# Two sets of matmuls at the beginning of each half move from a run of six into the middle of the next fill

## The chip, the cores and the metric

One core of a Trainium2 chip (trn2) runs the kernel. The metric is device time in microseconds of one execution. The profile is of one such execution, taken by the hardware profiler; its times are counted from the span's start.

## What is computed

A position-dependent causal convolution of seven taps (weights by a softmax over the taps, eight heads) makes one vector of 192 numbers for each of 16384 tokens. A two-layer gated network then works on these vectors; it is where nearly all of TensorE's time goes.

```python
w = weight_gen - np.max(weight_gen, axis=-1, keepdims=True)
w = np.exp(w)
w = w / (np.sum(w, axis=-1, keepdims=True) + 1e-09)
...
out = np.einsum('bshk,bskhg->bshg', w, x_unf)        # x: 16384 x 192
...
h = x @ w_in                                         # 192 -> 2048
relu6 = np.clip(h + 3.0, 0.0, 6.0)
g = h * relu6 / 6.0
return (g @ w_out).astype(np.float32)                # 2048 -> 192
```

## The kernel before

**Tiles.** The 16384 tokens are worked in 32 halves of 512 tokens, two halves to a pair (`PAIRS` is 16). In a half, the hidden width of 2048 is cut into 16 tiles of 128. Two neighbouring tiles make a duo, so a half has 8 duos. In the code `d` counts duos through a pair (16 of them) and `d % HALF_DUOS` is the duo's place in its half, 0 to 7; I call that place 0 to 7 of the half.

**Precision.** Each float32 factor is split into a high and a low part in float32r, and a product is made of the high part with both and the low part with the high one. This makes several passes over the same tile.

**Two halves of the array.** All matmuls use 64 rows of the array. One stream uses rows 0 to 63 (upper), the other rows 64 to 127 (lower), and both run at the same time. I call the two streams lanes. In a fill, lines 708 and 719 are issued for the upper lane and 709 and 720 for the lower one, in turn.

**Fill.** The first matrix product of a duo's two tiles goes into two PSUM banks named `work`. `fill_first` (L708, L709) makes five passes, each a matmul of 512 columns in each lane, the last of 256; `fill_second` (L719, L720) makes five more with the lanes' tiles exchanged, so that both tiles have had both row halves. There are four banks, so the banks of a duo are used again two duos later.

**From a filled bank to the second product.** ScalarE computes relu (L444), VectorE multiplies with the clipped value in place (L545), ScalarE copies to `g_hi` (L449) and VectorE makes `g_lo`, the remainder (L550). When `g_lo` of a tile is ready, the bank is free and the tile can be multiplied.

**Sets.** `multiply` makes the second matrix product: for a tile it adds to four PSUM banks named `sums`. A set is one tile, one of the two row halves (`part`) and two of the four banks (`group`): two matmuls of 384 columns with `g_hi` (L741), one in each lane, and two of 192 columns with `g_lo` (L744). A tile takes four sets, a half 64. `odd_first` says which lane takes the even banks; it changes from one call of `multiply` to the next, and each call waits on the semaphore `turned`, which says that the call before is through.

**The order.** `duo` writes TensorE's order out by hand: `fill_first`, some sets, `fill_second`, some sets. Which sets stand where is told by `parts_after`. Nearly everywhere four sets stand after each fill. At a half's end the last tile must be finished, and the sums must be read out (L474, L573) before the next half's first sets can begin. So place 1 has two sets after its second fill, and place 2 has four after its first fill and six after its second: the second part of the half's tiles 0 and 1, and the first part of tile 2. The next fill, place 3's first, waits in `bank_free` for `g_lo` of tile 3.

**Loop.** The first and the last pair are written out; the 14 between are a loop, whose body begins with place 3 of a half. So its back edge lies right behind six sets. The other engines have programs of their own, and DMAs are issued from SyncE's queue; none of them is touched by the change.

Of the kernel before, what the change touches and what calls it, by code (L numbers as in the profile page):

```python
# [49 lines left out]
HALF_DUOS = TILES // 2  # L50
FIRST_DUO = 2
# [17 lines left out]
SPLIT_TAP = 6  # L69


TRANSPOSE_DUO = 6
TRANSPOSE_PARTS = 2


def slot(m):

    return (m // TILES) % 2, m % TILES


def in_first_round(q):

    return isinstance(q, int) and q == 0


def bank_of(q, m):

    return (m if in_first_round(q) and m < 2 * TRANSPOSE_DUO else m + 2) % BANKS


def parts_after_transposes(d, second_fill):

    return {(6, 0): [(10, 0)], (6, 1): [(10, 1), (11, 0)], (7, 0): [(11, 1)], (7, 1): [(12, 0)]}[d, second_fill]


def parts_after(d, second_fill):

    h = d % HALF_DUOS
    before, recent, new = 2 * d - 4, 2 * d - 3, 2 * d - 2
    if second_fill:  # L100
        return {1: [(recent, 1)], 2: [(before, 1), (recent, 1), (new, 0)]}.get(h, [(recent, 1), (new, 0)])
    return {2: [(before, 0), (recent, 0)]}.get(h, [(before, 1), (recent, 0)])


def turns_before(q, d, second_fill):

    ended = (d > HALF_DUOS + 1) + (d > DUOS + 1)
    transposes = 0 if in_first_round(q) and d < TRANSPOSE_DUO else TRANSPOSE_PARTS
    return 1 + 2 * (DUOS - 1) * q + 2 * (d - FIRST_DUO) + second_fill - ended + transposes


def skipped(m, last):

    return last and m >= ROUND
# [12 lines left out]
def inputs_split(q, half):  # L127

    return 3 * (2 * q + half + 1)
# [77 lines left out]
def turned_pair(t):  # L207

    return t.work_all[:, 0:2 * N]
# [227 lines left out]
def scalar_program(nc, act, dram, t, s):  # L437
# [19 lines left out]
    def x_hi_first(half, bank_pair, bank_b):  # L457
        if half == 1:
            act.wait_ge(s.transposed, TRANSPOSE_PARTS)
        nc.scalar.copy(by_rows_a(t.xt_a[:, half, 0, :]), banks_a(bank_pair)).then_inc(s.xt_hi_ready, 1)  # L460
        for odd in range(2):
            nc.scalar.copy(by_rows_b(block_b(t, half, odd, odd)), bank_b(t, odd)).then_inc(s.xt_hi_ready, 1)
# [14 lines left out]
    def duo(q, d, first=False, more=True, last=False):  # L477
# [4 lines left out]
        if skipped(2 * d, last):  # L482
            return
        if first and d == TRANSPOSE_DUO:
            x_hi_first(1, turned_pair(t), turned_b)
# [41 lines left out]
def vector_program(nc, dve, t, s):  # L527
# [48 lines left out]
    def duo(q, d, first=False, more=True, last=False):  # L576
# [4 lines left out]
        if skipped(2 * d, last):  # L581
            return
        if first and d == TRANSPOSE_DUO:
            x_lo_first(1, turned_pair(t), turned_b)
# [69 lines left out]
def tensor_program(nc, pe, t, s):  # L654
# [28 lines left out]
    def products(q, m, r):  # L683

        half, j = slot(m)
        bank = t.work[bank_of(q, m)]
        rows = ROWS[r]
        cols = slice(j * P, (j + 1) * P)
        hi_b = bank.rearrange("p (i o c) -> p i o c", o=2, c=P)[:, :, r, :]
        return [(bank[:], t.w_in[rows, 0, 0, cols], t.xt_a[rows, half, 0, :]),  # L690
                (bank[:], t.w_in[rows, 0, 0, cols], t.xt_a[rows, half, 1, :]),
                (bank[:], t.w_in[rows, 1, 0, cols], t.xt_a[rows, half, 0, :]),
                (bank[:], t.w_in[rows, 0, 1, cols], t.xt_b[rows, half, :]),
                (hi_b, t.w_in[rows, 1, 1, cols], block_b(t, half, r, r))]
# [6 lines left out]
    def fill_first(q, d, last=False):  # L701

        if skipped(2 * d, last):
            return
        if d % HALF_DUOS == 0:
            pe.wait_ge(s.xt_lo_ready, inputs_split(q, d // HALF_DUOS))
        for i, (upper, lower) in enumerate(zip(products(q, 2 * d, 0), products(q, 2 * d + 1, 1))):
            nc.tensor.matmul(*upper, start=(i == 0), stop=False)  # L708
            ins = nc.tensor.matmul(*lower, start=(i == 0), stop=False)  # L709
        ins.then_inc(s.filled_first, 1)  # L710

    def fill_second(q, d, last=False):

        if skipped(2 * d, last):
            return
        pe.wait_ge(s.filled_first, duos_filled(q, d))
        both = list(zip(products(q, 2 * d + 1, 0), products(q, 2 * d, 1)))
        for i, (upper, lower) in enumerate(both):
            ins_upper = nc.tensor.matmul(*upper, start=False, stop=(i == len(both) - 1))  # L719
            ins_lower = nc.tensor.matmul(*lower, start=False, stop=(i == len(both) - 1))  # L720
        ins_upper.then_inc(s.filled[1], 1)
        ins_lower.then_inc(s.filled[0], 1)

    def multiply(q, tiles, odd_first, turns, first=False, by_sets=False):


        if turns is not None:
            pe.wait_ge(s.turned, turns)
        order = [(m, part, group) for m, part in tiles for group in range(2)]
        if by_sets:  # L730
            order = sorted(order, key=lambda o: o[2])
        for i, (m, part, group) in enumerate(order):
            j = slot(m)[1]
            if part == 0 and group == 0:
                pe.wait_ge(s.g_lo_ready, tiles_done(q, m))
            sets = [(n, ROWS[(n + odd_first) % 2]) for n in (2 * group, 2 * group + 1)]
            last_part = j == TILES - 1 and part == 1
            for n, rows in sets:
                if j == 0 and part == 0 and not first:
                    pe.wait_ge(s.out_staged, GT * 2 * q + GT * (m // TILES - 1) + n + 1)  # L740
                nc.tensor.matmul(t.sums[n][:, 0:2 * D], t.g_hi[rows, m % G_SLOTS, n * P:(n + 1) * P],  # L741
                                 t.w_out[rows, j, :], start=(j == 0 and part == 0), stop=False)
            for n, rows in sets:
                ins = nc.tensor.matmul(t.sums[n][:, D:2 * D], t.g_lo[rows, m % G_SLOTS, n * P:(n + 1) * P],  # L744
                                       t.w_out[rows, j, 0:D], start=False, stop=last_part)
            if last_part:
                ins.then_inc(s.sums_ready, 1)
            elif i == len(order) - 1:
                ins.then_inc(s.turned, 1)

    def duo(q, d, last=False):
        bank_free(q, 2 * d - 3, last)
        fill_first(q, d, last)
        starts = d % HALF_DUOS == FIRST_DUO
        multiply(q, parts_after(d, 0), 1, None if starts else turns_before(q, d, 0), by_sets=starts)
        fill_second(q, d, last)
        multiply(q, parts_after(d, 1), 0, turns_before(q, d, 1))

    def first_fill(d):

        waits = [(s.xt_hi_ready, 1), (s.w_in_lo, 1), (s.xt_lo_ready, 1), (s.xt_lo_ready, 3), None]
        passes = [0, 2, 1, 3, 4]
        both = list(zip(products(0, 2 * d, 0), products(0, 2 * d + 1, 1)))
        for i, wait in zip(passes, waits):
            if wait is not None and d == 0:
                pe.wait_ge(*wait)
            nc.tensor.matmul(*both[i][0], start=(i == 0), stop=False)
            ins = nc.tensor.matmul(*both[i][1], start=(i == 0), stop=False)  # L768
        ins.then_inc(s.filled_first, 1)

    pe.wait_ge(s.ident_ready, 1)
# [9 lines left out]
    first_fill(1)  # L781
    fill_second(0, 1)
    pe.wait_ge(s.w_out_lo, 1)
    multiply(0, [(0, 0)], 1, None, first=True)
    multiply(0, [(1, 0)], 1, 1)
    pe.wait_ge(s.w_in_lo, 2)
    bank_free(0, 1)
    fill_first(0, FIRST_DUO)
    fill_second(0, FIRST_DUO)
    multiply(0, parts_after(FIRST_DUO, 1), 0, 2)  # L790

    for d in range(FIRST_DUO + 1, FIRST_DUO + 1 + DUOS):
        for g in range(1, GROUPS):
            if slot(2 * d)[1] == g * EARLY and d < HALF_DUOS:
                pe.wait_ge(s.w_in_lo, g + 1)
            if d == 2 * g + 1:
                pe.wait_ge(s.w_out_lo, g + 1)
        if d == TRANSPOSE_DUO:
            bank_free(0, 2 * d - 3)
            pe.wait_ge(s.attn_ready, attended(0, 1))  # L800
            transpose_half(0)
            multiply(0, parts_after(d, 0), 1, turns_before(0, d, 0) - TRANSPOSE_PARTS)
            transpose_half(1)
            multiply(0, [(2 * d - 3, 1)], 0, turns_before(0, d, 1) - TRANSPOSE_PARTS)
        if d in (TRANSPOSE_DUO, TRANSPOSE_DUO + 1):
            if d == TRANSPOSE_DUO:
                bank_free(0, 2 * d - 1)
            else:
                pe.wait_ge(s.xt_lo_ready, inputs_split(0, 1))
            fill_first(0, d)  # L810
            multiply(0, parts_after_transposes(d, 0), 1, turns_before(0, d, 0))
            fill_second(0, d)
            multiply(0, parts_after_transposes(d, 1), 0, turns_before(0, d, 1))
        else:
            duo(0, d)
# [143 lines left out]
```

## Time and profile before

| what | value |
|---|---|
| median of 3 runs | 1167.03 us (1166.53 to 1169.72) |
| the profiled execution's own time | 1167.52 us |
| its span, first to last instruction | 1165.7 us |
| outside the span | 1.8 us |
| mean granted TensorE clock | 0.996 |
| TensorE matmuls busy | 1148.3 us, 99% of the span |
| VectorE, GpSimd, ScalarE busy | 68%, 67%, 57% |

The busy share of TensorE counts time in which at least one lane has a matmul under way. The starts of matmuls are recorded; their ends are modelled, so lengths of matmuls overlap and the distance between two starts is the better measure of pace.

### The profile page before, as it was taken

What the parts mean: (1) busy time and instruction counts of PE and PEld (TensorE: products, weight loads), DVE (VectorE), ACT (ScalarE), POOL (GpSimd) and SP (SyncE); (2) the same over time, 40 slices, a digit from 0 to 9 for tenths busy, and PEclk for the clock granted to TensorE, in tenths of its full rate; (3) what the DMA queues carried; (4) which work ended last, traced back from release to release, by engine and by line L of the source; (5) the groups of instructions that cost most, each with busy time, mean ns of one, the idle gap of its engine ahead of it and who ended that gap; (6) DMA issues with size and microseconds to landing.
All of it is one profiled execution on the core that took longest, in us unless ns stands there. A gap on an engine that the chain in (4) does not pass through costs nothing.

```text
span 1165.7 us, 33881 instructions
## 1 busy us (share of the span) xinstructions
PE 1148.3 (99%) x13504; PEld 1137.2 (98%) x13504; DVE 788.0 (68%) x1419; ACT 665.2 (57%) x1273; POOL 784.6 (67%) x530
## 2 busy tenths in 40 slices
PE   7899999999999999999999999999999999999997
PEld 5899999999999999999999999999999999999997
DVE  6976666667757677666676766667676676666664
ACT  3555555655656555555655656556556555565554
POOL 5985977678675787757777576786757877576000
PEclk9999999999999999999999999999999999999999
DMA  9013031311303132031311213122031310211100
GB/s 234 12 42 98 29 83 27 96 41 46 76 14 96 41 83 53 23 73 41 96 41 41 69 27 96 41 57 71 22 82 41 89 48 25 62 41 41 42 15 15
DMA packets 57833, 65.97 MB, mean 57 GB/s; under 512 B 8399, under 2 KB 50895, under 8 KB 55883
## 3 DMA queue, kind: packets, MB, share of 16 engines
q1 hardware_dynamic: 57803, 65.55, 21.7%
q8 instruction: 21, 0.34, 0.1%
q14 instruction: 9, 0.07, 0.0%
HBM read 41.14 MB, written 24.38 MB: 56 GB/s over the span
## 4 chain that ended last, share of the span: by engine, by line
PE 95%; DVE 2%; DMA 2%; SPq 1%; ACT 0%; issue 0%; DVEq 0%; ACTq 0%
PE sums L741 44%; PE work L708 13%; PE work L719 13%; PE work L720 12%; PE work L709 12%; DMA w_out_raw<-moe_w_out_dram 2%; PE sums L744 1%; DVE w_out L615 1%; DVE g_lo L550 1%; DVE work L545 0%; ACT g_hi L449 0%; SPq L279 0%; DVE w_in L609 0%; SPq L271 0%; SPq L277 0%
## 5 line engine op out<-in xcount | busy, mean ns | idle before, releaser
L741 PE MATMUL sums<-w_out,g_hi 64*128 64x384 f32 x4096 | 661.0, 352 | 2.0 <-DVE g_lo L550 1.5
L744 PE MATMUL sums<-w_out,g_lo 64*128 64x192 f32 x4096 | 612.9, 248 | 1.1 <-issue 1.1
L741 PEld LDWEIGHTS sums<-w_out,g_hi 64*128 64x128 f32 x4096 | 553.0, 184 | 6.3 <-issue 2.7
L744 PEld LDWEIGHTS sums<-w_out,g_lo 64*128 64x128 f32 x4096 | 558.4, 187 | 0.0
L545 DVE SCALAR_TENSOR_TENSOR work<-relu,work 128x512 f32<-128x512 f32 x512 | 331.2, 692 | 312.7 <-ACT relu L444 310.7
L444 ACT ACTIVATE relu<-work 128x512 f32<-128x512 f32 x512 | 279.3, 601 | 330.6 <-PE work L720 330.1
L449 ACT CAST g_hi<-work 128x512 fp32r<-128x512 f32 x512 | 300.8, 588 | 81.3 <-DVE work L545 78.8
L550 DVE TENSOR_TENSOR g_lo<-work,g_hi 128x512 fp32r<-128x512 f32 x512 | 330.1, 687 | 14.4
L252 POOL TENSOR_TENSOR pool_acc<-pool_acc,pool_prod 128x768 f32<-128x768 f32 x155 | 286.6, 1849 | 0.0
L250 POOL TENSOR_TENSOR pool_prod<-x_in,w_soft 128x768 f32<-128x768 f32 x150 | 232.8, 1552 | 0.2
L708 PE MATMUL work<-xt_a,w_in 64*128 64x512 f32 x762 | 226.4, 403 | 3.7 <-DVE g_lo L550 2.2
L719 PE MATMUL work<-xt_a,w_in 64*128 64x512 f32 x768 | 229.4, 404 | 0.2
L720 PE MATMUL work<-xt_a,w_in 64*128 64x512 f32 x768 | 229.6, 404 | 0.0
L709 PE MATMUL work<-xt_a,w_in 64*128 64x512 f32 x762 | 226.6, 403 | 0.0
L387 POOL TENSOR_TENSOR xt_a<-stage,xt_a 128x512 fp32r<-128x512 f32 x30 | 38.6, 1288 | 186.6 <-ACT xt_b L455 186.6
L720 PE MATMUL work<-xt_b,w_in 64*128 64x512 f32 (+1 forms) x512 | 130.4, 333 | 0.0
L719 PE MATMUL work<-xt_b,w_in 64*128 64x512 f32 (+1 forms) x512 | 130.3, 333 | 0.0
L709 PE MATMUL work<-xt_b,w_in 64*128 64x512 f32 x508 | 129.0, 333 | 0.0
L708 PE MATMUL work<-xt_b,w_in 64*128 64x512 f32 x508 | 129.0, 333 | 0.0
L708 PEld LDWEIGHTS work<-xt_a,w_in 64*128 64x128 f32 x762 | 121.9, 185 | 4.5 <-DVE g_lo L550 2.4
L719 PEld LDWEIGHTS work<-xt_a,w_in 64*128 64x128 f32 x768 | 123.6, 186 | 1.9 <-PE work L768 1.0
L720 PEld LDWEIGHTS work<-xt_a,w_in 64*128 64x128 f32 x768 | 123.6, 186 | 0.3
(61 smaller groups left out, 1006.2 us busy)
## 6 DMA issues: line engine op xcount, KB each, us to landing
x_in<-x_dram SPq DMA_DIRECT2D x60, 336.0 KB, 5.7
turned_dram<-stage SPq DMA_DIRECT2D x30, 384.0 KB, 2.4
out_dram<-x_first SPq DMA_DIRECT2D x120, 96.0 KB, 1.8
stage<-turned_dram SPq DMA_DIRECT2D x120, 64.0 KB, 1.9
stage<-turned_dram SPq DMA_DIRECT2D x120, 32.0 KB, 1.8
w_raw<-weight_gen_dram SPq DMA_DIRECT2D x60, 56.0 KB, 5.3
w_out_raw<-moe_w_out_dram SPq DMA_DIRECT2D x1, 1152.0 KB, 18.4
x_first<-x_dram SPq DMA_DIRECT2D x2, 384.0 KB, 5.4
```

The lines of the kernel that those rows point to most:

```text
L250: eng.tensor_tensor(prod[k % 3], x_tap(x, half, k), w_tap(t, half, k), ALU.mult).then_inc(step, 1)
L252: eng.tensor_tensor(acc, acc, prod[(k - 1) % 3], ALU.add).then_inc(step, 1)
L444: nc.scalar.activation(t.relu[:, m % 2, :], t.work[bank_of(q, m)][:], ACT.Relu, bias=3.0).then_inc(s.relu_ready, 1)
L449: nc.scalar.copy(t.g_hi[:, m % G_SLOTS, :], t.work[bank_of(q, m)][:]).then_inc(s.g_hi_ready, 1)
L545: nc.vector.scalar_tensor_tensor(bank[:], t.relu[:, m % 2, :], 6.0, bank[:], ALU.min, ALU.mult).then_inc(s.gated, 1)
L550: nc.vector.tensor_tensor(t.g_lo[:, m % G_SLOTS, :], t.work[bank_of(q, m)][:], f32(t.g_hi[:, m % G_SLOTS, :]), ALU.subtract).then_inc(s.g_ ...
L708: nc.tensor.matmul(*upper, start=(i == 0), stop=False)
L709: ins = nc.tensor.matmul(*lower, start=(i == 0), stop=False)
L719: ins_upper = nc.tensor.matmul(*upper, start=False, stop=(i == len(both) - 1))
L720: ins_lower = nc.tensor.matmul(*lower, start=False, stop=(i == len(both) - 1))
L741: nc.tensor.matmul(t.sums[n][:, 0:2 * D], t.g_hi[rows, m % G_SLOTS, n * P:(n + 1) * P], t.w_out[rows, j, :], start=(j == 0 and part == 0), ...
L744: ins = nc.tensor.matmul(t.sums[n][:, D:2 * D], t.g_lo[rows, m % G_SLOTS, n * P:(n + 1) * P], t.w_out[rows, j, 0:D], start=False, stop=las ...
```

## The change

Two of the six sets, the first part of tile 2 of a half, leave the run behind place 2's second fill. They are now issued inside place 3's first fill, after its second pass (`LATE_AFTER = 2`), so that the fill is two passes, two sets, three passes. `parts_after` now lists sets and not parts, since a part is no longer whole in every list; `both` writes out the two groups of one. The call of `multiply` with four sets no longer adds to `turned` (`ends=False`), the one inside the fill does, so the count stays what it was. The flag `by_sets` goes, with its order written out instead.

```diff
+LATE_DUO, LATE_AFTER = 3, 2
...
+def both(m, part):
+    return [(m, part, 0), (m, part, 1)]
...
     if second_fill:
-        return {1: [(recent, 1)], 2: [(before, 1), (recent, 1), (new, 0)]}.get(h, [(recent, 1), (new, 0)])
-    return {2: [(before, 0), (recent, 0)]}.get(h, [(before, 1), (recent, 0)])
+        parts = {1: both(recent, 1), 2: both(before, 1) + both(recent, 1)}
+        return parts.get(h, both(recent, 1) + both(new, 0))
+    parts = {2: [(before, 0, 0), (recent, 0, 0), (before, 0, 1), (recent, 0, 1)]}
+    return parts.get(h, both(before, 1) + both(recent, 0))
...
         for i, (upper, lower) in enumerate(zip(products(q, 2 * d, 0), products(q, 2 * d + 1, 1))):
+            if i == LATE_AFTER and d % HALF_DUOS == LATE_DUO:
+                multiply(q, both(2 * d - 4, 0), 0, None)
             nc.tensor.matmul(*upper, start=(i == 0), stop=False)
             ins = nc.tensor.matmul(*lower, start=(i == 0), stop=False)
...
-    def multiply(q, tiles, odd_first, turns, first=False, by_sets=False):
+    def multiply(q, order, odd_first, turns, first=False, ends=True):
...
-            elif i == len(order) - 1:
+            elif ends and i == len(order) - 1:
                 ins.then_inc(s.turned, 1)
...
-        multiply(q, parts_after(d, 1), 0, turns_before(q, d, 1))
+        multiply(q, parts_after(d, 1), 0, turns_before(q, d, 1), ends=d % HALF_DUOS != LATE_DUO - 1)
```

On TensorE, in the written-out first pair between places 2 and 3 of its second half, the rows from the end of the run's third set on were these before (L741 and L744 are sets, L708 and L709 the fill; a wait stands in brackets):

```order
L741 MATMUL sums<-w_out,g_hi 128x384 x2
L744 MATMUL sums<-w_out,g_lo 128x192 x2
L741 MATMUL sums<-w_out,g_hi 128x384 [waits g_lo_ready]
L741 MATMUL sums<-w_out,g_hi 128x384
L744 MATMUL sums<-w_out,g_lo 128x192 x2
L741 MATMUL sums<-w_out,g_hi 128x384 x2
L744 MATMUL sums<-w_out,g_lo 128x192 x2
L708 MATMUL work<-xt_a,w_in 128x512 [waits g_lo_ready]
L709 MATMUL work<-xt_a,w_in 128x512
L708 MATMUL work<-xt_a,w_in 128x512
L709 MATMUL work<-xt_a,w_in 128x512
```

At the same place they are now these (the lines are ten to thirteen further down: L751 and L754 are sets, L721 and L722 the fill):

```order
L751 MATMUL sums<-w_out,g_hi 128x384 x2
L754 MATMUL sums<-w_out,g_lo 128x192 x2
L721 MATMUL work<-xt_a,w_in 128x512 [waits g_lo_ready]
L722 MATMUL work<-xt_a,w_in 128x512
L721 MATMUL work<-xt_a,w_in 128x512
L722 MATMUL work<-xt_a,w_in 128x512
L751 MATMUL sums<-w_out,g_hi 128x384 [waits g_lo_ready]
L751 MATMUL sums<-w_out,g_hi 128x384
L754 MATMUL sums<-w_out,g_lo 128x192 x2
L751 MATMUL sums<-w_out,g_hi 128x384 x2
L754 MATMUL sums<-w_out,g_lo 128x192 x2
L721 MATMUL work<-xt_a,w_in 128x512
```

The fill's wait for `g_lo` of tile 3 now stands behind four sets and not six, and the sets of tile 2 split the fill. At the loop's back edge TensorE's rows were these before:

```order
L741 MATMUL sums<-w_out,g_hi 128x384 x2
L744 MATMUL sums<-w_out,g_lo 128x192 x2
L816 UNCONDITIONAL_BRANCH
L816 BRANCH_PREFETCH_HINT
L816 ISA
L708 MATMUL work<-xt_a,w_in 128x512 [waits g_lo_ready]
L709 MATMUL work<-xt_a,w_in 128x512
```

They are now these; the two sets have passed over the back edge to the beginning of the body, with one register operation that works out what they wait for:

```order
L754 MATMUL sums<-w_out,g_lo 128x192 x2
L826 UNCONDITIONAL_BRANCH
L826 BRANCH_PREFETCH_HINT
L826 ISA
L721 MATMUL work<-xt_a,w_in 128x512 [waits g_lo_ready]
L722 MATMUL work<-xt_a,w_in 128x512
L721 MATMUL work<-xt_a,w_in 128x512
L722 MATMUL work<-xt_a,w_in 128x512
L745 REGISTER_ALU
L751 MATMUL sums<-w_out,g_hi 128x384 [waits g_lo_ready]
```

Nothing else moved: the rest of TensorE's rows, and those of the other engines, stand as before.

## Rows read from the trace of the kernel before

**Rows 1.** The page: busy time, share of the span, instructions of each engine.
```profile
PE 1148.3 (99%) x13504; PEld 1137.2 (98%) x13504; DVE 788.0 (68%) x1419; ACT 665.2 (57%) x1273; POOL 784.6 (67%) x530
```
**Rows 2.** Groups by line and shape, whole span: busy, mean ns | idle before, releaser.
```profile
L741 PE MATMUL sums<-w_out,g_hi 64*128 64x384 f32 x4096 | 661.0, 352 | 2.0 <-DVE g_lo L550 1.5 <-PE sums L744 0.3
...
L708 PE MATMUL work<-xt_a,w_in 64*128 64x512 f32 x762 | 226.4, 403 | 3.7 <-DVE g_lo L550 2.2 <-DVE w_in L609 1.5
```
**Rows 3.** Timeline of TensorE, mid-kernel: start, length; first matmuls of three fills.
```profile
604.02 0.42 PE L720 MATMUL work<-xt_a,w_in 64*128 64x512 f32 x1
...
604.11 0.42 PE L719 MATMUL work<-xt_a,w_in 64*128 64x512 f32 x1
...
610.64 0.42 PE L709 MATMUL work<-xt_a,w_in 64*128 64x512 f32 x1
```
**Rows 4.** The same timeline: place 3's first fill, 26 halves apart.
```profile
107.52 0.42 PE L709 MATMUL work<-xt_a,w_in 64*128 64x512 f32 x1
...
1025.49 0.42 PE L709 MATMUL work<-xt_a,w_in 64*128 64x512 f32 x1
```
**Rows 5.** The same timeline, first pair: first matmuls of fills, each pair two fills apart.
```profile
35.48 0.41 PE L719 MATMUL work<-xt_a,w_in 64*128 64x512 f32 x1
...
39.83 0.41 PE L719 MATMUL work<-xt_a,w_in 64*128 64x512 f32 x1
...
61.36 0.41 PE L719 MATMUL work<-xt_a,w_in 64*128 64x512 f32 x1
61.37 0.41 PE L720 MATMUL work<-xt_a,w_in 64*128 64x512 f32 x1
...
65.70 0.41 PE L719 MATMUL work<-xt_a,w_in 64*128 64x512 f32 x1
```
**Rows 6.** Groups by line and shape, TensorE, window 57.60 to 67.20.
```profile
L719 PE MATMUL work<-xt_a,w_in 64*128 64x512 f32 x9 | 2.6, 397 | 0.0
```
**Rows 7.** The same, window 566.5 to 601.8.
```profile
L719 PE MATMUL work<-xt_a,w_in 64*128 64x512 f32 x24 | 7.1, 402 | 0.0
```
**Rows 8.** Busy time in windows; the third last number is the granted clock.
```profile
57.60:67.20 9.60, 9.60 (x116) 9.04 (x114) 5.95 (x10) 4.58 (x9) 9.52 (x6) 1.00 0.01 2
566.51:601.81 35.30, 35.30 (x419) 35.30 (x418) 24.83 (x47) 20.89 (x41) 22.75 (x17) 1.00 0.32 79
```
**Rows 9.** Timeline of TensorE: fills around two runs of six sets.
```profile
69.49 0.41 PE L720 MATMUL work<-xt_a,w_in 64*128 64x512 f32 x1
...
72.23 0.41 PE L709 MATMUL work<-xt_a,w_in 64*128 64x512 f32 x1
...
74.42 0.42 PE L720 MATMUL work<-xt_a,w_in 64*128 64x512 f32 x1
...
76.63 0.42 PE L709 MATMUL work<-xt_a,w_in 64*128 64x512 f32 x1
...
1058.00 0.41 PE L720 MATMUL work<-xt_a,w_in 64*128 64x512 f32 x1
...
1060.73 0.41 PE L709 MATMUL work<-xt_a,w_in 64*128 64x512 f32 x1
...
1062.92 0.42 PE L720 MATMUL work<-xt_a,w_in 64*128 64x512 f32 x1
```
**Rows 10.** Timelines of VectorE and of weight loads, one half's places 2 and 3.
```profile
597.19 1.15 DVE L573 SCALAR_TENSOR_TENSOR x_first<-sums,x_first 128x192 f32<-128x192 f32 x4 [0.95 <-ACT x_first L474]
...
598.36 0.27 PEld L741 LDWEIGHTS sums<-w_out,g_hi 64*128 64x128 f32 x2
...
599.70 1.29 DVE L550 TENSOR_TENSOR g_lo<-work,g_hi 128x512 fp32r<-128x512 f32 x2
...
601.15 0.27 PEld L741 LDWEIGHTS sums<-w_out,g_hi 64*128 64x128 f32 x2
```
**Rows 11.** Timeline of TensorE, two waits of the first pair, idle time in brackets.
```profile
32.55 0.45 PE L741 MATMUL sums<-w_out,g_hi 64*128 64x384 f32 x2 [0.70 <-DVE g_lo L550]
...
52.12 0.50 PE L708 MATMUL work<-xt_a,w_in 64*128 64x512 f32 x1 [2.20 <-DVE g_lo L550]
```

More of the change, by code:

```diff
@@ L88, in bank_of @@
     return (m if in_first_round(q) and m < 2 * TRANSPOSE_DUO else m + 2) % BANKS
+def both(m, part):
+    return [(m, part, 0), (m, part, 1)]
 def parts_after_transposes(d, second_fill):
-    return {(6, 0): [(10, 0)], (6, 1): [(10, 1), (11, 0)], (7, 0): [(11, 1)], (7, 1): [(12, 0)]}[d, second_fill]
+    return {(6, 0): both(10, 0), (6, 1): both(10, 1) + both(11, 0), (7, 0): both(11, 1),
+            (7, 1): both(12, 0)}[d, second_fill]
 def parts_after(d, second_fill):
@@ L716, in fill_second @@
         pe.wait_ge(s.filled_first, duos_filled(q, d))
[L717 to L720, printed above, removed]
+        passes = list(zip(products(q, 2 * d + 1, 0), products(q, 2 * d, 1)))
+        for i, (upper, lower) in enumerate(passes):
+            ins_upper = nc.tensor.matmul(*upper, start=False, stop=(i == len(passes) - 1))
+            ins_lower = nc.tensor.matmul(*lower, start=False, stop=(i == len(passes) - 1))
         ins_upper.then_inc(s.filled[1], 1)
         ins_lower.then_inc(s.filled[0], 1)
-    def multiply(q, tiles, odd_first, turns, first=False, by_sets=False):
+    def multiply(q, order, odd_first, turns, first=False, ends=True):
         if turns is not None:
             pe.wait_ge(s.turned, turns)
-        order = [(m, part, group) for m, part in tiles for group in range(2)]
-        if by_sets:
-            order = sorted(order, key=lambda o: o[2])
         for i, (m, part, group) in enumerate(order):
@@ L754, in duo @@
         starts = d % HALF_DUOS == FIRST_DUO
-        multiply(q, parts_after(d, 0), 1, None if starts else turns_before(q, d, 0), by_sets=starts)
+        multiply(q, parts_after(d, 0), 1, None if starts else turns_before(q, d, 0))
         fill_second(q, d, last)
-        multiply(q, parts_after(d, 1), 0, turns_before(q, d, 1))
+        multiply(q, parts_after(d, 1), 0, turns_before(q, d, 1), ends=d % HALF_DUOS != LATE_DUO - 1)
     def first_fill(d):
@@ L762, in first_fill @@
         passes = [0, 2, 1, 3, 4]
-        both = list(zip(products(0, 2 * d, 0), products(0, 2 * d + 1, 1)))
+        pairs = list(zip(products(0, 2 * d, 0), products(0, 2 * d + 1, 1)))
         for i, wait in zip(passes, waits):
@@ L766, in first_fill @@
                 pe.wait_ge(*wait)
-            nc.tensor.matmul(*both[i][0], start=(i == 0), stop=False)
-            ins = nc.tensor.matmul(*both[i][1], start=(i == 0), stop=False)
+            nc.tensor.matmul(*pairs[i][0], start=(i == 0), stop=False)
+            ins = nc.tensor.matmul(*pairs[i][1], start=(i == 0), stop=False)
         ins.then_inc(s.filled_first, 1)
@@ L783, in tensor_program @@
     pe.wait_ge(s.w_out_lo, 1)
-    multiply(0, [(0, 0)], 1, None, first=True)
-    multiply(0, [(1, 0)], 1, 1)
+    multiply(0, both(0, 0), 1, None, first=True)
+    multiply(0, both(1, 0), 1, 1)
     pe.wait_ge(s.w_in_lo, 2)
@@ L789, in tensor_program @@
     fill_second(0, FIRST_DUO)
-    multiply(0, parts_after(FIRST_DUO, 1), 0, 2)
+    multiply(0, parts_after(FIRST_DUO, 1), 0, 2, ends=False)
     for d in range(FIRST_DUO + 1, FIRST_DUO + 1 + DUOS):
@@ L803, in tensor_program @@
             transpose_half(1)
-            multiply(0, [(2 * d - 3, 1)], 0, turns_before(0, d, 1) - TRANSPOSE_PARTS)
+            multiply(0, both(2 * d - 3, 1), 0, turns_before(0, d, 1) - TRANSPOSE_PARTS)
         if d in (TRANSPOSE_DUO, TRANSPOSE_DUO + 1):
```

## The prediction, made before the changed kernel was run

> **What bounds the kernel now.** I read the page first: TensorE is busy for 99% of the span, the others for two thirds at most [rows 1]. So only two things can move the time: TensorE's few waits, and the pace at which it works when it doesn't wait. The groups by line say how much the waits are: the sets' first matmuls saw 2.0 us of idle time in the whole run, the fills' first 3.7 us, with the waits for `g_lo` at 1.5 and 2.2 [rows 2]. All of it is less than 0.6% of the time, and the two longest pieces, 0.70 and 2.20 us, lie in the first pair [rows 11]. The reader is to see that the run of six sets makes nobody wait in the body of the kernel.
>
> Then I read the pace from the starts of the fills in the timeline. I call a fill and the four sets behind it a step. In the middle of the kernel three steps take 610.64 - 604.02 = 6.62 us, 2.207 each [rows 3]. In the first pair two steps take 39.83 - 35.48 = 4.35 us and two others 65.70 - 61.36 = 4.34 us, 2.1725 each [rows 5]. The work of a step is the same, and nothing waits in either. So TensorE has **two paces**, 1.6% apart. The granted clock is 1.00, the level of 2.4 GHz, in a window of either kind [rows 8], and even the modelled length of a fill's matmul differs, 397 ns against 402 [rows 6, 7]. The slow pace rules nearly everywhere: 26 halves from 107.52 to 1025.49 us are 35.307 us each [rows 4], which is 16 x 2.207 (a half is 16 fills and 64 sets, whatever their order).
>
> What ends the quick pace? In the first pair it holds through all fills from 35.48 to 69.49 us, with runs of two and four sets. The fill at 69.49 with the first unbroken run of six behind it still takes 2.74 us, which is 2.17 and two sets at 0.57; the step after the run takes 2.19, and the next, from 74.42 to 76.63, 2.21 [rows 9]. The run of six in the very first half, which did no harm, was broken after its fourth set by 0.70 us of idle time [rows 11]. Much later the quick pace comes back for one fill, at 1058.00, presumably after a late read-out; that fill and its six sets take 2.73, and the step behind them again 2.19 [rows 9]. Both times the quick pace met a whole run of six it was gone behind it, and never behind a run of four. At the slow pace the upper lane starts 0.09 us behind the lower [rows 3], at the quick one 0.01 us ahead [rows 5], but I have no proof that the lead matters. I can't say what in TensorE holds the pace; the argument is that six sets in a row end it and standstills bring it back.
>
> **The change part by part.**
>
> *The run becomes four sets.* If six in a row is what ends the quick pace, the quick pace found in the first pair can go on. Gain in a half: 35.307 - 16 x 2.1725 = 0.547 us. There are 32 halves; the first is quick already, and I leave out the last two, where a late start and the end mix the paces. 29 x 0.547 = 15.9 us. The bounds are 0 (the pace stays slow) and 32 x 0.57 = 18 us.
>
> *The sets inside the fill.* No matmul is added. The fill is entered once more from sets and left once more for sets, 32 times. No row shows a split fill. Lower bound: no cost, since sixteen fills and 64 sets make up a half exactly (16 x 2.207 = 35.31 us), though one fill there has two sets behind it and one has six: where the sets stand cost nothing. Upper bound, the dearest beginning of a set in the rows: 0.45 us for its first matmul after a standstill [rows 11] against a mean of 0.352 [rows 2], 0.10 x 32 = 3.1 us. I take 0, since the split fill never stands still, and keep 3.1 for the range.
>
> *The wait for tile 3 comes two sets earlier.* In a typical half VectorE ends `g_lo` of tile 3 at 599.70 + 1.29 = 600.99 us. The weights that now follow the fourth set, those of the fifth, are loaded at 601.15 [rows 10]; the fill's will be due there: 0.16 us in hand. How much does the handing over take? VectorE's last read-out ended at 597.19 + 1.15 = 598.34, and the weight load that waits for it, the second of two, began at 598.36 + 0.27 - 0.18 = 598.45, in its usual rhythm [rows 10]. So 0.11 us is enough, and 0.05 remains. At the quick pace TensorE comes two steps, 0.07 us, earlier to this place: the wait may cost 0.02 us a half, 0.6 in all. Behind it on TensorE stands everything, but ScalarE and VectorE have the two sets' time more for the tiles that follow. The two sets' own wait, for tile 2, is over by then, as the fill has waited for tile 3.
>
> *In the first half* the 0.70 us before the moved sets [rows 11] becomes a wait of the fill, and 0.57 us of sets now come after it rather than during it. The wait of 2.20 us at 52.12 [rows 11] is for VectorE's `g_lo`, and takes this up: 0, or 0.6 if it doesn't.
>
> *The semaphore `turned`* is now raised inside the fill, and the next call waits for it three passes later, about 0.6 us by a pass of 0.23: no idle time. The loop's back edge comes before the wait rather than between the sets and the wait. No DMA and no queue of SyncE or GpSimd is passed.
>
> *Sum.* 1167.52 (the profiled execution's own time, span and 1.8 around it) - 15.9 = 1151.6 us; the median of the runs is 0.5 lower than that execution, so 1151.1 for a median. I say 1151.5.
>
> [...]
>
> **The rivals.**
>
> *The pace stays slow (same, 1167).* The split fill may itself end the quick pace: four sets, two passes, two sets, three passes, four sets is nearly as dense in sets as the run of six, with only two passes to recover in. Once slow, nothing in the body brings the quick pace back: in 26 halves nothing did [rows 4]. Then only the price of the split is left, 0 to 3.1 us: 1167.0 to 1170, most likely 1167.3. For it speaks that two cases are few; against it that the passes stand exactly where the run was cut.
>
> *The pace is quick for part of the time (faster, 1155 to 1164).* One lane may stay quick and the other not, or some half's late read-out may switch it. Half of the gain is 1159.
>
> *The earlier wait binds (slower, 1171).* If handing over takes longer before a fill than before a set, place 3 stands still in every half. It decides from 0.16 us on; at 0.28 each of 31 halves loses 0.12, 3.7 us, with the pace slow: 1171. Against it: the handover at 598.45 with 0.11, and that a standstill may bring the quick pace back and so pay for itself.
>
> **How the numbers follow.** Quick throughout 0.40, quick in part 0.12, the same 0.40, slower 0.08. A change under 0.3% (3.5 us) can't be told from none here. The first case gives the time, 1151.5 (its own range 1149.5 to 1154.5, from 18 us of gain to 0.6 of waits, 0.6 at the start and 1.8 of a dearer split). Since the second-largest case is the same time as before, the range must reach it: 1149.5 to 1169, which leaves out the slower case and the dearer half of the bound on the split.
>
> **What would show it.** Right: steps of 2.17 us in the middle of the kernel, halves of 34.8 us, and upper and lower lanes close together or at any rate no change of pace behind place 3. The split shows as the fill's second and third passes with two sets of 0.57 us between. If the split ends the quick pace, the steps turn to 2.21 behind the first split fill of the second half, near 75 us. If the wait binds, idle time stands before the fill's line in the groups by line, ended by `g_lo`, some 0.1 us x 31. The prediction is wrong if steps stay at 2.207 although no run of six is left: then the run's length wasn't what ended the quick pace, or the split does the same.

## The result, and the profile after

The changed kernel takes **1151.04 us** (median of 4 runs, 1150.68 to 1154.23) against 1167.52 (4 runs, 1166.53 to 1169.72) on the same chip: a ratio of 0.986, 95% interval 0.9842 to 0.9877. The prediction was 1151.5. The profiled execution happens to be the longest of the four (1154.23, span 1152.4).

TensorE is as full as before; its line of the page, against [rows 1], has 12.2 us less:

```profile
PE 1136.1 (99%) x13504; PEld 1120.3 (97%) x13504; DVE 786.6 (68%) x1419; ACT 665.7 (58%) x1273; POOL 784.8 (68%) x530
```

The waits are small as before. The groups by line and shape (busy, mean ns of one | idle time before, with what ended it) answer to [rows 2]: 0.8 us before the sets' first matmuls, 3.9 before the fills'.

```profile
L751 PE MATMUL sums<-w_out,g_hi 64*128 64x384 f32 x4096 | 667.5, 351 | 0.8 <-PE sums L754 0.3 <-DVE g_lo L561 0.2
...
L721 PE MATMUL work<-xt_a,w_in 64*128 64x512 f32 x762 | 228.2, 399 | 3.9 <-DVE g_lo L561 2.2 <-DVE w_in L620 1.7
```

So the gain is one of pace. The timeline of TensorE (start, length) in the middle of the kernel, and place 3's first fill 28 halves apart, answer to [rows 3, 4]:

```profile
73.15 0.42 PE L722 MATMUL work<-xt_a,w_in 64*128 64x512 f32 x1
...
604.68 0.41 PE L722 MATMUL work<-xt_a,w_in 64*128 64x512 f32 x1
...
611.20 0.41 PE L733 MATMUL work<-xt_a,w_in 64*128 64x512 f32 x1
...
1048.13 0.41 PE L722 MATMUL work<-xt_a,w_in 64*128 64x512 f32 x1
```

Three steps take 6.52 us, 2.173 each, and a half 974.98 / 28 = 34.82 us instead of 35.307. The granted clock (third last number of a window) is 1.00, as in [rows 8]; this half is one of the shortest:

```profile
630.18:664.95 34.77, 34.77 (x419) 34.77 (x418) 24.80 (x47) 20.88 (x41) 22.80 (x17) 1.00 0.32 79
```

**Where the 13.3 us between the two spans lie.** From place 3 at 72.23 us to place 3 at 1060.73 [rows 9] the kernel before took 988.50 us; the same 28 halves now take 974.98: 13.52 won. What comes behind these halves is 0.70 us shorter, and the start is 0.92 later in this execution (73.15 against 72.23). The late start is the clock's: shortly behind TensorE's wait of 2.21 us for `g_lo`, which ends at 51.80, the granted clock was 0.50, the level of 1.2 GHz, for 3.41 us.

```profile
52.79:56.20 3.41, 3.41 (x24) 2.97 (x23) 0.94 (x3) 0.00 (x0) 3.41 (x3) 0.50 0.00 0
```

From that fill to the one two on, TensorE took 57.25 - 51.80 = 5.45 us. Before it took 56.01 - 52.12 = 3.89, at a clock of 1.00 behind the same wait. No run here shows that the change brings this on: of the twelve test kernels' traces, some have a stretch at 0.50 near there and some have none.

**The split fill itself** is the most telling place. This is place 3's first fill in one half, L722 the lower lane, L721 the upper:

```profile
595.41 0.41 PE L722 MATMUL work<-xt_a,w_in 64*128 64x512 f32 x1
...
595.50 0.42 PE L721 MATMUL work<-xt_a,w_in 64*128 64x512 f32 x1
595.66 0.39 PE L722 MATMUL work<-xt_a,w_in 64*128 64x512 f32 x1
595.76 0.39 PE L721 MATMUL work<-xt_a,w_in 64*128 64x512 f32 x1
595.89 0.44 PE L751 MATMUL sums<-w_out,g_hi 64*128 64x384 f32 x2
...
598.16 0.41 PE L733 MATMUL work<-xt_a,w_in 64*128 64x512 f32 x1
...
598.26 0.41 PE L732 MATMUL work<-xt_a,w_in 64*128 64x512 f32 x1
598.41 0.39 PE L733 MATMUL work<-xt_a,w_in 64*128 64x512 f32 x1
598.51 0.39 PE L732 MATMUL work<-xt_a,w_in 64*128 64x512 f32 x1
```

The reader is to see two things. Between the passes there are now sets, from 595.89 on. And the upper lane comes to this fill at the slow pace (first pass 0.42 us long, the next 0.26 behind it), the lower one at the quick (0.41, 0.25). One fill later both are quick (0.41, 0.25), with the upper lane 0.10 us behind the lower, so its lag is no mark of the slow pace. The lanes have each a pace of their own, and no run longer than four stood ahead of this place. That did not fit my reasons, and the experiments went after it.

### The profile page after: what moved, and what is told of

Its sections match the earlier page's. It is cut to its first block, busy times and chain, and to the rows that moved or that the text cites. A ratio compares the mean times of both kernels' runs of the same rounds, so it can differ in the third digit from the quotient of the medians.

```text
span 1152.4 us, 33881 instructions
## 1 busy us (share of the span) xinstructions
PE 1136.1 (99%) x13504; PEld 1120.3 (97%) x13504; DVE 786.6 (68%) x1419; ACT 665.7 (58%) x1273; POOL 784.8 (68%) x530
## 4 chain that ended last, share of the span: by engine, by line
PE 95%; POOL 2%; DVE 2%; DMA 0%; ACT 0%; SPq 0%; issue 0%; DVEq 0%; POOLq 0%; ACTq 0%
PE sums L751 42%; PE work L722 12%; PE work L733 12%; PE work L721 12%; PE work L732 11%; PE sums L754 6%; POOL pool_acc L263 1%; POOL pool_prod L261 1%; DVE stage L644 1%; DMA x_first<-x_dram 0%; DVE g_lo L561 0%; POOL pool_acc L254 0%; DVE w_out L626 0%; DVE work L556 0%; ACT g_hi L460 0%
## 5 line engine op out<-in xcount | busy, mean ns | idle before, releaser
L751 PE MATMUL sums<-w_out,g_hi 64*128 64x384 f32 x4096 | 667.5, 351 | 0.8 <-PE sums L754 0.3
L754 PE MATMUL sums<-w_out,g_lo 64*128 64x192 f32 x4096 | 614.0, 247 | 0.6 <-issue 0.6
L751 PEld LDWEIGHTS sums<-w_out,g_hi 64*128 64x128 f32 x4096 | 549.1, 184 | 5.5 <-issue 1.8
L754 PEld LDWEIGHTS sums<-w_out,g_lo 64*128 64x128 f32 x4096 | 549.3, 187 | 0.1
L721 PE MATMUL work<-xt_a,w_in 64*128 64x512 f32 x762 | 228.2, 399 | 3.9 <-DVE g_lo L561 2.2
L722 PE MATMUL work<-xt_a,w_in 64*128 64x512 f32 x762 | 228.7, 399 | 0.0
L722 PE MATMUL work<-xt_b,w_in 64*128 64x512 f32 x508 | 127.8, 331 | 0.0
L721 PE MATMUL work<-xt_b,w_in 64*128 64x512 f32 x508 | 127.7, 331 | 0.0
L721 PEld LDWEIGHTS work<-xt_a,w_in 64*128 64x128 f32 x762 | 121.9, 185 | 4.6 <-DVE g_lo L561 2.4
```

## The experiments

**Theory one** is the prediction's: an unbroken run of more than four sets ends the quick pace, and without one it lasts. **Theory two**: the split is what works; two sets inside a fill bring a slow lane back to the quick pace. **Theory three**: the fill's wait for tile 3, two sets earlier than before, resets the pace in each half. Lines of the experiments' kernels differ by a few from those of the change. Each kernel is timed against the one before on the same chip. In the first passes of a fill, 0.42 us is the slow pace and 0.41 the quick one.

**Five sets and one.**

```diff
-        parts = {1: both(recent, 1), 2: both(before, 1) + both(recent, 1)}
+        parts = {1: both(recent, 1), 2: both(before, 1) + both(recent, 1) + [(new, 0, 0)]}
...
-                multiply(q, both(2 * d - 4, 0), 0, None)
+                multiply(q, [(2 * d - 4, 0, 1)], 0, None)
```

> Five sets stand in a row behind place 2's second fill and one stands inside place 3's first fill. Theory one (a run of more than four sets in a row ends the quick pace): 1167 us, halves of 35.3 us. If it takes six to end it: 1151 and halves of 34.8. Theory two (the split of the fill keeps the quick pace, the run's length is nothing): 1151, as the fill is still split. Theory three (the fill's wait, which comes earlier, resets the pace in each half): the wait comes one set earlier than before and not two, so it is seldom met; 1160 to 1167.

Measured: 1166.07 us, ratio 0.9992 (0.9982 to 1.0001). The gain is gone. The fills from place 3 on:

```profile
600.96 0.42 PE L722 MATMUL work<-xt_a,w_in 64*128 64x512 f32 x1
...
603.42 0.41 PE L733 MATMUL work<-xt_a,w_in 64*128 64x512 f32 x1
...
605.61 0.42 PE L722 MATMUL work<-xt_a,w_in 64*128 64x512 f32 x1
```

The fill with one set in it starts slow, the next starts quick, and the one after is slow again: one set inside a fill helps for one step (2.19 us from 603.42) and no longer. Theory one had this number, though not the one quick step, which ended with only four sets behind its fill; theory two did not have it in the form that any split will do.

**The split in place 2's second fill**, with tile 0's second part; place 3's fill is whole and waits where it did before.

```diff
-        parts = {1: both(recent, 1), 2: both(before, 1) + both(recent, 1)}
+        parts = {1: both(recent, 1), 2: both(recent, 1) + both(new, 0)}
...
-            if i == LATE_AFTER and d % HALF_DUOS == LATE_DUO:
-                multiply(q, both(2 * d - 4, 0), 0, None)
...
+            if i == LATE_AFTER and d % HALF_DUOS == LATE_DUO - 1:
+                multiply(q, both(2 * d - 4, 1), 0, turns_before(q, d, 1), ends=False)
             ins_upper = nc.tensor.matmul(*upper, start=False, stop=(i == len(passes) - 1))
...
```

> The run is cut in another place: two sets (second part of tile 0) stand inside place 2's second fill, four behind it, and place 3's first fill is whole, with its wait for tile 3 where it was before the change. Theory one (run length): 1151 us, halves of 34.8. Theory two (a split fill keeps the pace): 1151 too. Theory three (the earlier wait resets the pace): 1167, halves of 35.3, as the wait is back in its old place.

Measured: 1154.99 us, 0.9898 (0.9881 to 0.9914). The wait is back in its old place and most halves are quick: of the 28 from 71.49 to 1048.12 us, 22 take 34.77 us on average. So theory three falls. The other six take 35.27: in them the lower lane turns slow with place 3's second fill, the second behind the split, and stays so to the next split. Here are place 3's first fills around a quick half and a slow one, 34.78 and 35.27 us:

```profile
594.59 0.41 PE L720 MATMUL work<-xt_a,w_in 64*128 64x512 f32 x1
...
629.37 0.41 PE L720 MATMUL work<-xt_a,w_in 64*128 64x512 f32 x1
...
664.64 0.41 PE L720 MATMUL work<-xt_a,w_in 64*128 64x512 f32 x1
```

A split fill is thus no warrant for the half behind it, and a quick lane can turn slow with no run longer than four.

**A run of six elsewhere**, at place 5's second fill, with place 3's fill split as in the change.

```diff
-        parts = {1: both(recent, 1), 2: both(before, 1) + both(recent, 1)}
+        parts = {1: both(recent, 1), 2: both(before, 1) + both(recent, 1), 4: both(recent, 1),
+                 5: both(before, 0) + both(recent, 1) + both(new, 0)}
...
```

> The changed kernel with a new run of six: two sets pass from behind place 4's second fill to behind place 5's. Theory one (run length): the pace turns slow behind place 5 in each half. If the next half's read-out brings it back at place 2, some ten of sixteen steps are slow, 10 x 0.0345 = 0.34 us in each of 31 halves, 1161 to 1162 us; if nothing brings it back, 1166 to 1167. Theory two (the split keeps the pace) and theory three (the earlier wait keeps it), if they hold against a run of six elsewhere too: 1151; if they only restore it at place 3, they too give 1161 to 1162, with the return at place 3 and not at place 2.

Measured: 1160.91 us, 0.9945 (0.9929 to 0.9962). Fills of one half, from place 3's first (598.35, split) past place 5's second (609.21, six sets behind it):

```profile
596.14 0.42 PE L734 MATMUL work<-xt_a,w_in 64*128 64x512 f32 x1
...
598.35 0.42 PE L723 MATMUL work<-xt_a,w_in 64*128 64x512 f32 x1
...
609.21 0.41 PE L734 MATMUL work<-xt_a,w_in 64*128 64x512 f32 x1
...
611.96 0.41 PE L723 MATMUL work<-xt_a,w_in 64*128 64x512 f32 x1
...
614.15 0.42 PE L734 MATMUL work<-xt_a,w_in 64*128 64x512 f32 x1
...
616.35 0.42 PE L723 MATMUL work<-xt_a,w_in 64*128 64x512 f32 x1
```

Both parts are to be seen in one half. The run of six ends the quick pace: 2.75 us for the step that holds it, 2.19, then 2.20. And it is the split fill that brings it back, not the read-out at place 2, which the slow pace survives (596.14 to 598.35 is 2.21).

**The run of six kept, and the fill split all the same.**

```diff
-        parts = {1: both(recent, 1), 2: both(before, 1) + both(recent, 1)}
+        parts = {1: both(recent, 1), 2: both(before, 1) + both(recent, 1) + both(new, 0)}
...
-                multiply(q, both(2 * d - 4, 0), 0, None)
+                multiply(q, both(2 * d - 4, 1), 1, turns_before(q, d, 0), ends=False)
...
```

> The run of six stays as before the change, with the fill's wait behind it, and place 3's first fill is split all the same, by the two sets of tile 2's second part, which stood behind it. Theory one (run length): 1167 us, halves of 35.3. Theory two (the split keeps the pace): 1151, halves of 34.8. Theory three (the earlier wait): 1167.

Measured: 1152.43 us, 0.9881 (0.9864 to 0.9897). Place 3's first fill 27 halves apart gives 939.68 / 27 = 34.80 us:

```profile
106.32 0.41 PE L722 MATMUL work<-xt_a,w_in 64*128 64x512 f32 x1
...
1046.00 0.41 PE L722 MATMUL work<-xt_a,w_in 64*128 64x512 f32 x1
```

The whole gain is there with the run of six in place. As a statement of what made the change faster, theory one falls; theory two holds.

**The order of before, with place 5's first fill split.**

```diff
-LATE_DUO, LATE_AFTER = 3, 2
+SPLIT_DUO, LATE_AFTER = 5, 2
...
+            if i == LATE_AFTER and d % HALF_DUOS == SPLIT_DUO:
+                multiply(q, both(2 * d - 4, 1), 1, turns_before(q, d, 0), ends=False)
...
```

> The order of before with its run of six, and place 5's first fill split after its second pass by two of the four sets that stood behind it. If a split fill brings a slow lane back to the quick pace and the run of six ends it: slow steps (2.207) from place 3 to place 5, quick ones (2.173) from place 5 to place 2, some 12 x 0.0345 = 0.41 us won in each of 31 halves, 1153 to 1155 us. If the split of place 3's fill worked only because it stands right behind the run: 1167. Theory one (run length alone): 1167.

Measured: 1155.72 us, 0.9906 (0.9889 to 0.9922). The fill at 604.18 is the split one; the two steps before it take 4.41 us, its own 2.21, the next 2.17:

```profile
599.77 0.42 PE L722 MATMUL work<-xt_a,w_in 64*128 64x512 f32 x1
...
604.18 0.42 PE L722 MATMUL work<-xt_a,w_in 64*128 64x512 f32 x1
...
606.39 0.41 PE L733 MATMUL work<-xt_a,w_in 64*128 64x512 f32 x1
...
608.56 0.41 PE L722 MATMUL work<-xt_a,w_in 64*128 64x512 f32 x1
```

The split needn't stand at the run.

**Four sets and no split, with a longer fill.**

```diff
-            if i == LATE_AFTER and d % HALF_DUOS == LATE_DUO:
-                multiply(q, both(2 * d - 4, 0), 0, None)
...
+        if d % HALF_DUOS == LATE_DUO:
+            passes = passes[:3] + passes[1:3] + passes[3:]
...
```

> No run of six and no split fill: the two sets of tile 2's first part are left out of the computation, and place 3's first fill is whole, with two of its passes made twice (0.46 us by a pass of 0.23) so that the half keeps its length but for 0.11 us. Theory one (only a run of more than four sets ends the quick pace): halves of 34.66 us, 1147 to 1148 in all. Theory two, as it stands now (TensorE falls into the slow pace without a run of six too, and only the split fill brings it back): halves of 35.20, 1163.

Measured: 1147.06 us, 0.9829 (0.9812 to 0.9845): theory one's number to the microsecond. But the kernel changed two things, and the next two runs took them apart.

**Four sets, no split, and the usual five passes.** Against the change, place 3's fill loses its sets and gets nothing for them.

```diff
-            if i == LATE_AFTER and d % HALF_DUOS == LATE_DUO:
-                multiply(q, both(2 * d - 4, 0), 0, None)
...
```

> As the run with four sets and the long whole fill, but with the five passes that a fill has everywhere: the two sets of tile 2's first part are left out of the computation, and nothing stands in their place. If the quick pace lives on wherever no run is longer than four: halves of 34.76 - 0.57 = 34.19 us, some 1133 us, and a little more where TensorE, which comes 0.57 us earlier to place 4, waits. If a lane that turns slow at the read-out needs the longer fill to come back: up to 35.31 - 0.58 = 34.73, 1149.

Measured: 1147.79 us, 0.9834 (0.9818 to 0.9851). With 0.57 us of sets left out of each half this is the slow pace: a half takes (1042.40 - 104.80) / 27 = 34.73 us, and three steps (638.86 - 632.24) / 3 = 2.207.

```profile
104.80 0.42 PE L720 MATMUL work<-xt_a,w_in 64*128 64x512 f32 x1
...
632.24 0.42 PE L731 MATMUL work<-xt_a,w_in 64*128 64x512 f32 x1
...
638.86 0.42 PE L720 MATMUL work<-xt_a,w_in 64*128 64x512 f32 x1
...
1042.40 0.42 PE L720 MATMUL work<-xt_a,w_in 64*128 64x512 f32 x1
```

No run is longer than four and no fill is split, and the pace is slow nevertheless. The half before, from 70.59 to 104.80, still took 34.21 at the quick pace; its last two steps, place 2's, are 2.167 and 2.190, and behind them every step is 2.207 until the next half's step with two sets. TensorE comes earlier to place 3 here, but that is not the reason: only later halves show a delay there, the lower lane's second pass 272 to 302 ns behind the first, and the upper lane, which has none, is as slow.

**The run of six, and the longer fill.**

```diff
+        parts = {1: both(recent, 1), 2: both(before, 1) + both(recent, 1) + both(new, 0)}
...
+            passes = passes[:3] + passes[1:3] + passes[3:]
...
```

> The run of six of before, and place 3's first fill whole, with two of its passes made twice, seven in all (so the output isn't the reference's). If two passes more in a row bring the quick pace back behind the run of six: halves of 34.76 + 0.46 = 35.23 us, 1164 to 1165. If they don't: 35.31 + 0.47 = 35.78, 1182.

Measured: 1165.30 us, 0.9986 (0.9976 to 0.9995), a half (1058.54 - 106.24) / 27 = 35.27:

```profile
106.24 0.41 PE L723 MATMUL work<-xt_a,w_in 64*128 64x512 f32 x1
...
1058.54 0.41 PE L723 MATMUL work<-xt_a,w_in 64*128 64x512 f32 x1
```

With seven passes the quick pace outlasts the run of six, and that pays for the 0.46 us of the two passes. So a longer fill can do what a split fill does, and the kernel with four sets and a longer fill owed its pace to that.

**Five sets and a fill of six passes.**

```diff
+        parts = {1: both(recent, 1), 2: both(before, 1) + both(recent, 1) + [(new, 0, 0)]}
...
+            passes = passes[:2] + passes[1:]
...
```

> Five sets in a row and a whole fill behind them: one of the two sets of tile 2's first part is left out of the computation, and the fill's second pass is made twice. If five in a row end the quick pace: halves of 35.31 - 0.29 + 0.23 = 35.25 us, 1165. If it takes six: 34.76 - 0.29 + 0.23 = 34.70, 1149.

Measured: 1148.82 us, 0.9843 (0.9826 to 0.9859), the quick pace, which by the two runs before I read as the sixth pass's doing; whether five sets alone would end it, this run can't say.

**A standstill in each half of the kernel before.**

```diff
         bank_free(q, 2 * d - 3, last)
+        if d % HALF_DUOS == 4:
+            pe.wait_ge(s.relu_ready, tiles_done(q, 2 * d - 1))
         fill_first(q, d, last)
```

> The kernel before with a wait that it doesn't need, for relu of the tile before, ahead of place 4's first fill: TensorE stands still for about 0.33 us in each half. If a standstill brings the quick pace back until the next run of six: 32 x 0.33 = 10.6 us of waits less 30 x 13 steps x 0.0345 = 13.5 us of pace, 1163 to 1165. If a standstill does nothing to the pace: 1177 to 1178.

Measured: 1178.60 us, 1.0101 (1.0084 to 1.0118), the number for a standstill that does nothing to the pace. Here the lanes must be read one by one (L719 and L708 are the upper, L720 the lower). The fill with the wait is at 612.21:

```profile
609.67 0.42 PE L719 MATMUL work<-xt_a,w_in 64*128 64x512 f32 x1
...
612.21 0.47 PE L708 MATMUL work<-xt_a,w_in 64*128 64x512 f32 x1 [0.17 <-ACT relu L444]
...
623.18 0.41 PE L720 MATMUL work<-xt_a,w_in 64*128 64x512 f32 x1
623.26 0.42 PE L719 MATMUL work<-xt_a,w_in 64*128 64x512 f32 x1
...
631.87 0.41 PE L720 MATMUL work<-xt_a,w_in 64*128 64x512 f32 x1
...
632.09 0.42 PE L719 MATMUL work<-xt_a,w_in 64*128 64x512 f32 x1
```

The upper lane's step to the wait is 2.54 us, 0.33 of delay as I had put (the row shows 0.17 idle, since ends are modelled). Behind it four steps of the lower lane take 631.87 - 623.18 = 8.69 us, 2.173 each, but those of the upper take 632.09 - 623.26 = 8.83, 2.207 each. So the standstill brought the quick pace back in one lane only, here as in nearly every half. The slower lane sets the time: a half is 35.65 us, 0.35 more than before, which is the price of the standstill with nothing given back.

**The split behind the fourth pass.**

```diff
-LATE_DUO, LATE_AFTER = 3, 2
+LATE_DUO, LATE_AFTER = 3, 4
```

> The changed kernel with the two sets one place further on in the fill, behind its fourth pass rather than its second. If any split fill brings the quick pace back: 1151, halves of 34.8. If two passes behind the four sets and three behind the two are needed: slow, 1163 to 1167. Theory one (run length): 1151.

Measured: 1157.36 us, 0.9916 (0.9899 to 0.9932): quick in the body, but place 3's step is 598.76 - 595.80 = 2.96 us instead of 2.75.

```profile
595.80 0.41 PE L722 MATMUL work<-xt_a,w_in 64*128 64x512 f32 x1
...
597.29 0.30 PE L722 MATMUL work<-xt_b,w_in 64*128 64x256 f32 x1
...
597.54 0.44 PE L751 MATMUL sums<-w_out,g_hi 64*128 64x384 f32 x2
...
598.76 0.41 PE L733 MATMUL work<-xt_a,w_in 64*128 64x512 f32 x1
```

The next call's sets start 0.25 us behind the fill's last pass, which takes 0.11 elsewhere. That call waits on `turned` for the moved sets, with one pass between and not three. The rows show no idle time, but the trace's semaphore events do show the wait: `turned` was raised at 597.49 us, and the weight load that waits for it began at 597.54. So the place inside the fill has a price, by that wait: 32 x 0.2 = 6.4 us, the difference to the change.

**One more split in the last pair.**

```diff
+            if i == LATE_AFTER and last and d == 5:
+                multiply(q, both(2 * d - 4, 1), 1, turns_before(q, d, 0), ends=False)
...
```

> The changed kernel with one more split, once in the whole run: place 5's first fill of the last pair's first half has two of its four sets behind its second pass. In the changed kernel the last pair goes at the slow pace from the loop's exit to the end, some 25 steps. If a split fill brings a slow lane back wherever it stands: those steps turn to 2.173 us behind it, 25 x 0.034 = 0.85 us, 1150.2 against 1151.0, which is too little to tell the times apart, so the steps decide. If it does nothing here: 1151 and steps of 2.207 to the end.

Measured: 1152.77 us, 0.9877 (0.9860 to 0.9893), not to be told from the change's 0.986. The step into the split fill at 1091.98 is 2.21 us, the one behind it 2.20, the next two 4.35 together:

```profile
1089.77 0.42 PE L735 MATMUL work<-xt_a,w_in 64*128 64x512 f32 x1
...
1091.98 0.42 PE L724 MATMUL work<-xt_a,w_in 64*128 64x512 f32 x1
...
1094.18 0.41 PE L735 MATMUL work<-xt_a,w_in 64*128 64x512 f32 x1
...
1098.53 0.41 PE L735 MATMUL work<-xt_a,w_in 64*128 64x512 f32 x1
```

I had miscounted its worth: in the change itself the slow steps end at place 3 of the next half, so some ten steps are mended and not 25, about 0.3 us.

## Why the prediction came out right

**The time and the two paces: right.** The gain was to be read from the pace, not from waits, and it was: 2.173 us a step, halves of 34.8, the waits as they were.

**"The run of six becomes four": the step that failed as a reason.** Half of it stands. A run of six does end the quick pace (the run moved to place 5). The other half, that without such a run the quick pace lasts, was drawn from the first pair, and is wrong: with four sets at most and whole fills of five passes the pace is slow from 104.80 us on. The trace before had a sign of it, behind the standstill at the loop's exit: with four sets between, the lower lane's first two passes are 254 ns apart at 1099.61 us and 264 at 1101.80. TensorE falls into the slow pace at place 2 too. In the changed kernel 15 of the 29 place 3 fills from 73.15 us on begin with at least one lane at the slow interval between its first two passes (263 or 264 ns against 252 to 255, by the starts in the timeline), and none of the fills behind them does. In three of them one lane had been slow since before place 2. It is the split that brings them back, in most halves anew, run of six or not.

**"The split costs 0": right as a price, wrong as an account.** Place 3's step takes 2.753 to 2.763 us in the undisturbed halves, where a quick step and two sets make 2.1725 + 0.571 = 2.744: about 0.01 a half, 0.3 in all. What I booked as a part without effect was the part that worked. My first rival had the sign the other way: that the split might end the quick pace.

**The size.** 28 halves won 13.5 us and not 28 x 0.547 = 15.3. Two of them, at 386 and 943 us, are 35.29 long: there the lower lane turns slow two fills behind the split and stays so for the half. The other 26 average (974.98 - 70.58) / 26 = 34.78, 0.02 over 34.76. Nor is the first pair all quick now, as it was before: its lower lane takes 2.207 us a step from 62.69 to 67.11 us. The medians differ by 16.5. The other executions of the change are 3.1 to 3.6 us shorter than the profiled one, and their mean granted clocks are 0.997 and 0.998 against 0.995. Span times mean clock is 1145.8 to 1147.0 us for all four, so by this estimate the clock explains most of the difference. That the median came within half a microsecond of the forecast is in part luck: the body won 1.8 us less than reckoned.

**The earlier wait: right.** No idle time stands before the fill's line in the body. In eight halves the lower lane's second pass comes 267 to 287 ns behind the first, more than the slow pace explains; both long halves begin so (278 and 287), but others that do are not long.

**The first half: right.** The 0.70 us [rows 11] is gone, and the wait of 2.20 is 2.21, so it took the time up.

**`turned`: right, and now with its edge.** Three passes behind the moved sets it costs nothing, one pass behind them 0.2 us.

**The standstills.** "Standstills bring the quick pace back" was too simple. The one in each half did so for one lane of the two. And the change's own at the loop's exit, of 0.61 us, left both lanes slow, 2.205 us a step, although it lies behind a split fill:

```profile
1085.66 0.25 PE L754 MATMUL sums<-w_out,g_lo 64*128 64x192 f32 x1 [0.61 <-issue]
...
1088.79 0.42 PE L722 MATMUL work<-xt_a,w_in 64*128 64x512 f32 x1
...
1093.20 0.42 PE L722 MATMUL work<-xt_a,w_in 64*128 64x512 f32 x1
```

**What stays open.** I have no mechanism. A split by two sets brings the quick pace back or keeps it, though not in every half, and one or two passes more do too; a split by one set does for a step only; a step with two sets instead of four, of which every half has one, does not. What in TensorE's two lanes these have in common, why a lane turns slow at place 2, and why a split fails in some halves, no run here shows. The Trainium skill's page "TensorE: Matmul & The Clock Gate", section "Back-to-back issue gap", says that in a stream of weight loads and matmuls both set the spacing, and gives one sustained figure for each of two widths. This case's traces disagree with one figure for a width: the same step, with the same weight loads, takes 2.173 or 2.207 us at a granted clock of 1.00.

## What to carry to other kernels

Where an engine is 99% busy and nothing waits, compare the same stretch of work at several places of the trace: if it takes two lengths at one clock, the order of instructions may be worth more than any wait that is left. Take the reason for the pace from an experiment on each half of the change, not from the two or three places where the trace happened to switch: here the forecast was right to half a microsecond with its main reason half wrong. Where two streams share an engine, read the pace of both: in the standstill run one lane alone would have told the opposite story. And when a test kernel has to fill a gap, ask what the filling does; two passes put in to keep a half's length were themselves the cure.

## What the hardware showed that I had not expected

Each of the two lanes has its own pace, quick or slow, and keeps it: at the change's place 3 one lane's first two passes stand 0.26 us apart, the other's 0.25, and behind the standstill four steps took 8.69 us in one lane and 8.83 in the other. The slow pace survives the read-out, the step with two sets and the loop's back edge (26 slow halves in a row before [rows 4]), and in most halves is ended by two sets between the passes of one fill. The same matmuls then take 1.6% less time for some fifteen steps, at the same granted clock.
